# Attention scores of three query tiles issued together, and row maxima of two heads in one instruction

## The edit

TensorE issues the scores of tiles 3, 2 and 0 of the next pair one behind another, ahead of transpose units 2 and 3, where unit 2 stood between tile 3 and tile 2. Heads A and B of a tile get columns at a constant distance in S, so that one VectorE instruction takes the row maxima of both heads; A3 and B3 now lie in the first two banks and the scores of tiles 2 and 0 in the other two. The masks of tiles 2 and 0 are added by one product for each head. ScalarE does the exponentials of A3 and B3 before the copies of units 2 and 3, where it did them between these copies, and it also copies unit 5, which VectorE did. The last 64 rows of the values are filled up to 128 with zeros, so that their product takes 128 rows. The semaphore counts follow from this.

```diff
--- before.py
+++ after.py
@@ -30,15 +30,17 @@
 
 
 
-REGIONS = [("A3", 3, 512), ("B3", 3, 512), ("A2", 2, 384), ("A0", 0, 128), ("B2", 2, 384), ("B0", 0, 128),
+REGIONS = [("A3", 3, 512), ("B3", 3, 512), ("A2", 2, 384), ("B2", 2, 384), ("A0", 0, 128), ("B0", 0, 128),
            ("T4", 4, 576), ("A1", 1, 256), ("B1", 1, 256)]
 R = {name: n for n, (name, _, _) in enumerate(REGIONS)}
 NR, NR1 = len(REGIONS), 6
 SUMS = [(0, 2), (2, NR1), (NR1, NR)]
 POFF = {"A3": 0, "A2": 512, "A0": 896, "B3": 1024, "B2": 1536, "B0": 1920, "A1": 2048, "B1": 2304, "T4": 2560}
 PCOLS = 3136
-BANK_READY = {"A2": NR1, "A0": NR1, "B2": NR1, "B0": NR1}
-BANK_MAX = {"A2": 4, "B2": 6}
+S_READY = {"A3": 2, "A2": 4, "A0": 4, "T4": 5, "A1": 7}
+SR = 7
+MAX_DONE = {"A3": 2, "B3": 2, "A2": 6, "A0": 6, "B2": 6, "B0": 6, "T4": 7, "A1": 9, "B1": 9}
+NORMS = ["A3", "B3", "A2", "A0", "B2", "B0", "T4", "A1", "B1"]
 
 UNITS = [[("A3", j) for j in range(4)], [("B3", j) for j in range(4)],
          [("A2", 0), ("A2", 1), ("A2", 2), ("A0", 0)], [("B2", 0), ("B2", 1), ("B2", 2), ("B0", 0)],
@@ -56,7 +58,7 @@
 HALFWAY = 3 * TILES // 4
 FIRST_POOL = 3
 SPLITS = WCH // 2
-UNIT_ACT, UNIT_DVE = [0, 2, 3, 4], [1, 5, 6]
+UNIT_ACT, UNIT_DVE = [0, 2, 3, 4, 5], [1, 6]
 
 
 def build(nc, qT_d, kT_d, v_main_d, v_tail_d, w_moe_d, g_d, emb_d, tau_d, w1_d, w2_d, out_d):
@@ -77,7 +79,7 @@
 
         ident = sb("ident", [P, P])
         mask_l = sb("mask_l", [P, P], BF16)
-        mask_r = sb("mask_r", [P, BLOCK], BF16)
+        mask_r = sb("mask_r", [P, 2, BLOCK], BF16)
         gcol = sb("gcol", [P, WCH])
         emb = sb("emb", [E, DM])
         emb_sq = sb("emb_sq", [E, DM])
@@ -124,7 +126,7 @@
         k_hi = sb("k_hi", [P, 2, SEQ], F32R, stack=split)
         k_lo = sb("k_lo", [P, 2, SEQ], F32R, stack=split)
         wraw = sb("wraw", [P, 2, 512], stack=split)
-        vt = sb("vt", [BLOCK, 2, 2, HD], stack=split)
+        vt = sb("vt", [P, 2, 2, HD], stack=split)
         split.close()
 
 
@@ -229,7 +231,7 @@
         w_lo_done = sem("w_lo_done")
 
         s_flat = S[:, :, :].rearrange("p a n -> p (a n)")
-        s_col = {"A3": 0, "A2": 512, "A0": 896, "B3": 1024, "B2": 1536, "B0": 1920, "A1": 1024, "B1": 1536, "T4": 0}
+        s_col = {"A3": 0, "B3": 512, "A2": 1024, "A0": 1408, "B2": 1536, "B0": 1920, "A1": 1024, "B1": 1536, "T4": 0}
 
         def scores_of(name):
             return s_flat[:, s_col[name]:s_col[name] + REGIONS[R[name]][2]]
@@ -352,7 +354,7 @@
             def load_values(n, u):
                 sp.dma_start(vm[:, u, :, :, :].rearrange("p j t d -> p (j t d)"),
                              v_main_d[bass.ds(n, 1)].rearrange("o p m -> p (o m)")).then_inc(ld_v[u], 16)
-                sp.dma_start(vt[:, u, :, :].rearrange("p t d -> p (t d)"),
+                sp.dma_start(vt[0:BLOCK, u, :, :].rearrange("p t d -> p (t d)"),
                              v_tail_d[bass.ds(n, 1)].rearrange("o p m -> p (o m)")).then_inc(ld_v[u], 16)
 
             def load_chunk(n, u):
@@ -467,16 +469,17 @@
             def split_hi(n, u, loads):
                 wait_reg(pool, ld_qk[u], loads * 64)
                 if not (type(n) is int and n < 2):
-                    wait_reg(pool, s_ready, n * NR - NR)
+                    wait_reg(pool, s_ready, n * SR - SR)
                 for to, raw_tile, scale in ((q_hi, q_raw, float(HD) ** -0.5), (k_hi, k_raw, 1.0)):
                     nc.gpsimd.tensor_scalar(to[:, u, :], raw_tile[:, u, :], scale, 1.0, ALU.mult, ALU.mult).then_inc(qk_hi, 1)
 
             def normalise(n, lo, hi):
                 for r in range(lo, hi):
-                    name, _, width = REGIONS[r]
                     for g, (start, _) in enumerate(SUMS):
                         if r == start:
                             wait_reg(pool, inv_done, n * len(SUMS) + (g + 1))
+                    name = NORMS[r]
+                    width, r = REGIONS[R[name]][2], R[name]
                     p = prob[:, POFF[name]:POFF[name] + width]
                     nc.gpsimd.tensor_scalar(p, p, rinv[:, r:r + 1], 1.0, ALU.mult, ALU.mult).then_inc(norm_done, 1)
 
@@ -566,7 +569,7 @@
                 for name in names:
                     r = R[name]
                     width = REGIONS[r][2]
-                    act.wait_ge(max_done, n * NR + BANK_MAX.get(name, r + 1))
+                    act.wait_ge(max_done, n * NR + MAX_DONE[name])
                     nc.scalar.activation(prob[:, POFF[name]:POFF[name] + width], scores_of(name), ACT.Exp,
                                          bias=nmax[:, r:r + 1], accum_out=psum_[:, r:r + 1]).then_inc(exp_done, 1)
 
@@ -585,19 +588,20 @@
             act.wait_ge(s_id, 3)
             nc.scalar.activation(nmax[:, 0:1], ident[:, 0:1], ACT.Exp).then_inc(s_warm, 1)
             act.wait_ge(s_gc, 1)
-            exps(0, [name for name, _, _ in REGIONS])
+            exps(0, NORMS)
 
             def act_body(b, c, last):
                 i = both(b, c)
                 bank = lambda u: (NU * c + u) % 2
                 unit(i, 0, bank(0))
-                unit(i, 2, bank(2))
                 if not last:
                     exps(i + 1, ["A3", "B3"])
+                unit(i, 2, bank(2))
                 unit(i, 3, bank(3))
                 if not last:
                     exps(i + 1, ["A2", "A0", "B2", "B0"])
                 unit(i, 4, bank(4))
+                unit(i, 5, bank(5))
                 split_hi(b, c)
                 if not last:
                     exps(i + 1, ["T4", "A1", "B1"])
@@ -737,6 +741,8 @@
             nc.vector.memset(row0[:], 0.0)
             nc.vector.memset(q_raw[HD:P, :, 4 * P:SEQ], 0.0)
             nc.vector.memset(q_raw[0:HD, :, SEQ:QW], 0.0)
+            nc.vector.memset(vt[BLOCK:P, :, :, :], 0.0)
+            nc.vector.memset(probT[BLOCK:P, 512 * (NU - 1):512 * (NU - 1) + P], 0.0)
             nc.vector.memset(carry[:], 1.0)
             nc.vector.memset(gcol[:, 0:2 * KD], 1.0)
             nc.vector.memset(mask_l[:], 0.0).then_inc(s_gm, 1)
@@ -769,9 +775,17 @@
             def maxes(n, names):
                 for name in names:
                     r = R[name]
-                    dve.wait_ge(s_ready, n * NR + BANK_READY.get(name, r + 1))
-                    nc.vector.tensor_reduce(nmax[:, r:r + 1], scores_of(name), AX.X, ALU.max,
-                                            negate=True).then_inc(max_done, 1)
+                    dve.wait_ge(s_ready, n * SR + S_READY[name])
+                    if name == "T4":
+                        nc.vector.tensor_reduce(nmax[:, r:r + 1], scores_of(name), AX.X, ALU.max,
+                                                negate=True).then_inc(max_done, 1)
+                        continue
+                    width, apart = REGIONS[r][2], s_col["B" + name[1]] - s_col[name]
+                    at = s_col[name] % apart
+                    heads = s_flat.rearrange("p (h c) -> p h c", c=apart)
+                    from_a = s_col[name] // apart
+                    nc.vector.tensor_reduce(nmax[:, r:r + 2], heads[:, from_a:from_a + 2, at:at + width], AX.X, ALU.max,
+                                            negate=True).then_inc(max_done, 2)
 
             def inverses(n, g):
                 lo, hi = SUMS[g]
@@ -805,8 +819,8 @@
                                         ALU.subtract).then_inc(qk_lo, 1)
 
             dve.wait_ge(s_warm, 1)
-            first_group = [name for name, _, _ in REGIONS[:NR1]]
-            second_group = [name for name, _, _ in REGIONS[NR1:]]
+            first_group = ["A3", "A2", "A0"]
+            second_group = ["T4", "A1"]
             q_rest(0, 0)
             k_rest(0, 0)
             maxes(0, first_group)
@@ -832,7 +846,6 @@
                     k_rest(i + 2, c % 2)
                 if not last:
                     inverses(i + 1, 1)
-                unit(i, 5, bank(5))
                 unit(i, 6, bank(6))
                 if not last:
                     maxes(i + 1, second_group)
@@ -1159,13 +1172,19 @@
                     for m, (q, k) in enumerate(terms):
                         for h, name in enumerate(names):
                             T.matmul(scores_of(name), q[part(h), u, P * tile:P * tile + P], k[part(h), u, 0:width],
-                                     start=(m == 0), stop=False)
+                                     start=(m == 0 and tile != 0), stop=False)
+                    if tile == 2:
+                        continue
                     for h, name in enumerate(names):
-                        T.matmul(scores_of(name)[:, width - BLOCK:width], mask_l[part(h), :], mask_r[part(h), :],
-                                 start=False, stop=True).then_inc(s_ready, 1)
+                        masked, ones = scores_of(name)[:, width - BLOCK:width], mask_r[part(h), 0, :]
+                        if tile == 0:
+                            bank = s_flat[:, s_col["AB"[h] + "2"]:s_col["AB"[h] + "2"] + 4 * P]
+                            masked = bank.rearrange("p (r c) -> p r c", c=P)[:, 2:4, BLOCK:P]
```

(16 more changed lines are left out.)

## The program it belongs to

```python
scores = scale * np.matmul(q, k.transpose(0, 1, 3, 2))
mask = block_i >= block_j                       # blocks of 64 positions
scores = np.where(mask, scores, -1000000000.0)
scores = scores - np.max(scores, axis=-1, keepdims=True)
attn = np.exp(scores)
attn = attn / (np.sum(attn, axis=-1, keepdims=True) + 1e-09)
return np.matmul(attn, v).astype(np.float32)
```

## The kernel as it stood

| | kernel before |
|---|---|
| median of three runs | 726.57 us |
| the profiled execution: its own time | 728.12 us |
| the profiled execution: span of the trace | 726.4 us |
| mean granted TensorE clock | 0.965 |
| busy: TensorE, VectorE, ScalarE, GpSimd | 91%, 65%, 45%, 30% |

### Profiler output for the unedited kernel

The page is one execution under the profiler, slowest core; times in us unless marked ns, Lnnn a source line. Parts: engine busy times, 40 slices in busy tenths (PEclk is TensorE's granted clock), DMA queues, the critical chain, the costliest instruction groups (busy, mean ns, idle before and its releaser), DMA issues.

```text
span 726.4 us, 14994 instructions
## 1 busy us (share of the span) xinstructions
PE 659.6 (91%) x4256; PEld 533.6 (73%) x4258; DVE 473.6 (65%) x1089; ACT 323.8 (45%) x694; POOL 217.0 (30%) x297
## 2 busy tenths in 40 slices
PE   2999999999699999999999714999999998999994
PEld 2888888887478888888888602788787876777873
DVE  5798989886247989898989999732222267353221
ACT  2677777776044444444444222532121256352211
POOL 3667666664011222222223244111111111111111
PEclk9999999999999999999999866899999999999998
DMA  6233433331300000000000052741111147441110
GB/s 160 73 101 118 126 112 99 105 96 34 115 1 30 29 14 29 14 29 14 29 14 29 15 188 74 257 161 43 43 42 33 41 157 262 151 142 45 44 45 23
DMA packets 26798, 57.01 MB, mean 78 GB/s; under 512 B 4865, under 2 KB 5889, under 8 KB 26642
## 3 DMA queue, kind: packets, MB, share of 16 engines
q1 hardware_dynamic: 23410, 46.19, 19.9%
q0 software_dynamic: 3360, 10.49, 4.3%
HBM read 47.21 MB, written 9.98 MB: 79 GB/s over the span
## 4 chain that ended last, share of the span: by engine, by line
PE 81%; DVE 8%; DMA 4%; issue 3%; ACT 2%; ACTq 1%; SPq 0%; POOL 0%; DVEq 0%; POOLq 0%
PE H L1258 14%; PE OE L1368 13%; PE HE L1368 12%; PE OUT L1268 12%; PE ring L1172 7%; PE O L1187 7%; PE S L1161 6%; DVE dot L887 3%; DMA raw<-in_w 3%; PE S L1154 2%; PE HTP L1345 2%; PE TR L1291 2%; ACT wx L673 1%; DMA emb_b<-emb_unit_rows 1%; PE XTP L1339 1%
## 5 line engine op out<-in xcount | busy, mean ns | idle before, releaser
L887 DVE SCALAR_TENSOR_TENSOR dot<-x,emb_b 128x512 bf16<-128x512 f32 x144 | 108.4, 806 | 0.0
L1368 PE MATMUL HE<-wx,x_hi 128*128 x320 | 105.9, 413 | 0.9 <-DVE wx L1040 0.6
L1368 PE MATMUL OE<-wx,t_hi 128*128 x320 | 103.4, 404 | 2.2 <-DVE t_lo L1095 2.2
L481 POOL TENSOR_SCALAR prob<-prob,rinv 128x512 f32<-128x512 f32 (+2 forms) x144 | 84.5, 607 | 60.9 <-DVE rinv L781 60.9
L1268 PE MATMUL OUT<-wx,t_hi 128*128 128x512 f32 x288 | 91.3, 399 | 2.6 <-DVE t_lo L878 2.6
L570 ACT ACTIVATE prob<-S,nmax 128x512 f32<-128x512 f32 (+2 forms) x144 | 77.8, 561 | 33.4 <-DVE nmax L773 33.4
L1258 PE MATMUL H<-wx,x_hi 128*128 128x512 f32 x288 | 83.1, 411 | 7.3 <-DVE x_lo L848 7.3
L773 DVE TENSOR_REDUCE nmax<-S 128x1 f32<-128x512 f32 (+2 forms) x144 | 65.8, 510 | 12.8 <-PE S L1164 11.7
L683 ACT ACTIVATE scr<-HE 128x512 f32<-128x512 f32 x40 | 23.9, 597 | 112.3 <-PE HE L1368 111.4
L1095 DVE TENSOR_TENSOR t_lo<-HTP,t_hi 128x512 fp32r<-128x512 f32 x40 | 27.6, 691 | 70.9 <-ACT t_hi L688 70.9
L1368 PEld LDWEIGHTS HE<-wx,x_hi 128*128 128x128 f32 x320 | 58.9, 193 | 19.0 <-issue 8.2
(11 more groups left out here) (202 smaller groups left out, 1186.5 us busy)
## 6 DMA issues: line engine op xcount, KB each, us to landing
raw<-in_w SPq DMA_DIRECT2D x40, 512.0 KB, 4.2
k_raw<-in_kT SPq DMA_DIRECT2D x16, 288.0 KB, 3.2
x_rows<-x SPq DMA_DIRECT2D x18, 256.0 KB, 2.0
vm<-in_v_main SPq DMA_DIRECT2D x16, 256.0 KB, 2.6
wraw<-in_w_moe SPq DMA_DIRECT2D x16, 256.0 KB, 3.1
q_raw<-in_qT SPq DMA_DIRECT2D x16, 144.0 KB, 3.0
q_raw<-in_qT SPq DMA_DIRECT2D x16, 128.0 KB, 2.8
emb_b<-emb_unit_rows SPq DMA_DIRECT2D x1, 2048.0 KB, 7.2
```

What stands on the lines that cost most here:

```text
L481: nc.gpsimd.tensor_scalar(p, p, rinv[:, r:r + 1], 1.0, ALU.mult, ALU.mult).then_inc(norm_done, 1)
L887: last = nc.vector.scalar_tensor_tensor(dot[:, e, :], x2[:, u, :], 1.0, emb_b[:, e, :], ALU.mult, ALU.mult, accum_out=logits[:, bass.ds(t, ...
L1368: mm = T.matmul(to, x[:, k, :], wx[:, bass.ds(par, 1), part, chunk, :].rearrange("p o n -> p (o n)"), start=(first and n == 0), stop=(last ...
```

## Forecast, written ahead of the run

TensorE's order was taken to bound the attention round; a new chain of 4.8 us in place of 4.23 adds 0.57 us in each of 15 rounds, 8.5 us, giving 735 us, with a range of 724 to 743 us.

## Measured

New time over old: 1.013, so slower.

The kernel after takes 735.88 us (median of six runs) against 726.57 us before (median of five): 1.013 times as long, with a 95% interval of 1.011 to 1.014, so 9.3 us slower. A sixth run before fell in a slow state of the chip, at 776.39 us, and is left out; with it the median is 727.05 us. The profiled execution has a span of 733.3 us and a mean granted TensorE clock of 0.967. The time is lost in the attention: its end, where the broadcast of the expert embeddings starts, moved from 183.10 to 191.92 us in the traces, by 8.82 us. The change does not touch the stages behind it; the execution traced after spent 1.9 us less in them than the one before, which is why the two spans differ by only 6.9 us.

A forecast was written before the change was run, and what follows sets the result against it.

The forecast's parts named there:

- What bounds the round: Attention: TensorE's order alone sets the 10.22 us round, with the other engines just early enough.
- What TensorE saves: Attention, TensorE: unit 2 joins unit 3, tile 3's scores join tile 2's, two mask products go; 0.4 us a round.
- The new chain: Tile 3's scores through VectorE maxima, ScalarE exponentials and copies to values of tiles 2 and 0: 4.8 us, before 4.23.
- The terms: 0.97 us to the maxima, 1.29 maxima, 1.32 two exponentials, 0.50 and 0.61 two copies, about 0.1 until TensorE goes on.
- The rest of the round: Behind the start of the values of tiles 2 and 0, the round stays on TensorE as it is.
- The sum: Attention: a round grows by 0.57 us, in 15 rounds with a next pair: 8.5 us, giving 735 us.
- What was held to be free: ScalarE: unit 5's copy fits before the exponentials of T4; VectorE gains idle time that nothing waits for.
- The two ends: Kernel time: 720.5 us if the copies come early enough, 743 us if unit 4's copy is late as well.
- a faster end: Copies come early enough after all; TensorE keeps its 0.4 us in 15 rounds, 6 us, so 720.5 us.
- the slower end: A longer wait of TensorE, if unit 4's copy is late as well, gives 743 us.

## Looking back

### Why the kernel became slower, and why the prediction was right

The main cause is one wait. TensorE needs the copies of transpose units 2 and 3 for the values of tiles 2 and 0, and it runs its instructions in order. The change puts these copies behind three things in a row: a maximum over both heads (1.24 us, where the first head's alone is there after 0.70), two exponentials, and, for unit 3, the copy of unit 2. TensorE gets there first and stands still, for 0.87 us in the round shown and 12.5 us over 15 rounds. It saves some time elsewhere, so the round grows from 10.22 to 10.89 us and the kernel from 726.57 to 735.88.

That the chain is the cause is shown. With the maxima of the two heads taken apart again, and nothing else changed, the kernel took 727.44 us (ratio to the kernel before 1.0009, 0.999 to 1.003) and the wait fell to 0.26 us. With the joint maximum kept, and the old orders on TensorE and ScalarE, it took 730.23 us (ratio 1.0040); with TensorE's old order alone, 735.77 us. Joint maximum and new order cost most together, since they lie one behind the other: in the old order ScalarE copies unit 2 while the maximum is taken, so that only part of the longer maximum is felt. The smaller parts of the change, the joined mask products and the zero-filled values, were not taken back alone; with the maxima apart the time is back at that of the kernel before with both of them in place, so neither can carry the loss.

Point by point:

- **What bounds the round.** The prediction held that TensorE alone sets the 10.22 us, with the other engines just early enough. The trace before has 0.5 us of TensorE's waits between 20 and 180 us. This held.
- **What TensorE saves.** Forecast 0.4 us a round for joining the scores and the transposes. Measured 0.37 us: 2.91 us in place of 3.28 from the scores of tile 3 to the first values. With TensorE's order alone put back the kernel took 735.77 us, no better and no worse, so the saving disappears in the wait, as forecast. With the copies moved between the two exponentials and the maxima apart, about half of it becomes time: a round of 10.05 us, 0.17 less than before, and 724.2 us, ratio 0.9956 (0.994 to 0.997). Of this gain 0.88 us are an earlier start of the first scores in the loop, as in the sum below.
- **The new chain.** Forecast 4.8 us from the scores of tile 3 to the values of tiles 2 and 0, in place of 4.23. Measured 4.88 us. The terms are right within 0.1 us but for the first: the maximum starts 1.14 us after the scores (131.63 - 130.49), forecast 0.97.
- **The rest of the round.** Forecast unchanged behind the start of these values. Measured 6.01 us (10.89 - 4.88) against 5.99 (10.22 - 4.23). The forecast did not mention the zero-filled values; the products at the end of a round fall from 1.31 to 1.17 us, but this does not make the rest of the round shorter.
- **The sum.** Forecast 0.57 us for each of 15 rounds, 8.5 us. Measured 0.67 us a round, 10.0 us for 15. Some of that is made up at the start: the first scores of tile 3 inside the loop begin at 20.76 us instead of 21.71. Of these 0.95 us, 0.34 stand already at the first scores of the kernel (10.79 instead of 11.13), of which no run shows the cause. The rest comes at the scores of T4, which start at 15.46 instead of 16.73, since they now wait for two exponentials and not four. None of this was in the sum. So the attention ends 8.82 us later and the median is 9.3 us higher, against 8.5 forecast: the agreement is a little better than its terms, and that part is luck.
- **What was held to be free.** Unit 5's copy on ScalarE: with this copy back on VectorE the kernel took 736.00 us, so it is free while TensorE waits in front of the values.
- **The two ends.** The forecast of a faster end, 720.5 us if the copies came early enough, treated the two copies as the only thing ScalarE owes TensorE. A late copy of unit 4 stood only at the slower end, 743 us, for which no sum was given. With both copies simply put ahead of the exponentials the kernel still took 734.02 us: the copy of unit 4, behind all exponentials, then comes late for unit 6, and TensorE waits 0.76 us there. In the order of the change this second wait is hidden behind the first. With a first exponential before the copies and the others behind them, the first wait was gone and 0.09 us of the second was left.

The granted clock has no part in it: in the attention it is 1.00 in both traces (18 to 185 us before, 20 to 175 us after), and these waits did not lower it.

### What to carry to other kernels

Before joining work on an engine that is busy all the time, look up what that engine needs from the others at the next point where it waits, and add up their chain from the same starting instruction: here TensorE reached the values of tiles 2 and 0 after 2.9 us and another 0.95 us for the values of tile 3, while the way through VectorE and ScalarE took 4.9 us, and this decided the change. Joining two small instructions into one also holds back the first result until the second is done; this was felt in full where ScalarE idled for the first result, and in part where it had a copy to make meanwhile. An order on one engine has to serve all waits of the others in the round: moving two copies forward past the exponentials only moved the wait to the next copy.

### What the runs showed of the hardware

One maximum over 1024 columns of PSUM took 1.24 us by the chain of waits, and two over 512 columns, one behind the other, 1.29 us. The single instruction saves 0.05 us of VectorE and delivers the first head's maximum 0.54 us later (1.26 against 0.72 us from its start to the exponential).

The Trainium skill, "VectorE: DVE Perf Modes", section "The TRN2 errata", gives a VectorE instruction from PSUM to SBUF, in its plain mode, a fixed cost of 120 cycles and one cycle of 0.96 GHz for each column; an estimate by it is 1.19 us for 1024 columns and 0.66 us for 512, so 0.125 us saved by joining two. The trace agrees with the duration of the joint one within 0.05 us, but not with the saving: 0.05 us, less than half of the fixed cost, was gained here. Why two instructions in a row cost less than twice one no run shows.
